# First layer of a two-layer network on one core: Strassen products from the second cycle on, weight sums made in the weight buffer

## The edit

Only cycle 0 stays plain. Cycles 1 to 5 become Strassen cycles, with 84 matmuls where a plain cycle has 96. The twelve weight units of the first layer become twelve "events": event e makes the split blocks and the split sums of one unit right in the weight buffer `wu` of the cycle that follows, and a DMA then keeps all of it in DRAM. The high parts are made by ACT, the sums by DVE, the low parts by POOL (before: by DVE). The sums T1 to T4 of the first third are made while attention ends, and split in cycle 0. Mean, Newton step and normalisation of the second third move: the mean to cycle 4, the Newton step and the scaling by it to the down-projection of g = 1. In all Strassen cycles of both layers, the roundings of the last blocks (C21 and C12 in the first layer, C12 in the second) move behind the copies of M1 of the next cycle, and M2 of unit 1 goes ahead of M6.

In the diff the parts stand in the order constants, SP, POOL, ACT, DVE, PE.

```diff
-SEQUENCE = (("M1", 0), ("M1", 1), ("M2", 0), ("M6", 0), ("M6", 1), ("M5", 0), ("M7", 0), ("M7", 1), ("M2", 1), ("M5", 1),
+SEQUENCE = (("M1", 0), ("M1", 1), ("M2", 0), ("M2", 1), ("M6", 0), ("M6", 1), ("M5", 0), ("M7", 0), ("M7", 1), ("M5", 1),
             ("M4", 0), ("M4", 1), ("M3", 0), ("M3", 1))
...
-PLAIN = CYC1 // NSPAN
-UNITS1, UNITS2 = 2 * PLAIN, NF2 // 2
-STAGES1 = 5
-RAW_IN_CYCLE = {0: (2, 3), 1: (4, 5), 2: (6, 7), 4: (10, 11)}
-SUMS_IN_CYCLE = {0: (0, 1), 1: (2, 3), 2: (4, 5), 3: (8,), 4: (9,), 5: (10, 11)}
-RAW_IN_DOWN, SUMS_IN_DOWN = (8, 9), (6, 7)
-MEAN_CYCLE = {1: 3, 2: 8}
-JOB_SLOTS = [("down", 1)] + [slot for g in range(2, HALVES1) for slot in [("cycle", n) for n in CYCLES_OF[g] if n != PLAIN + 2] + [("down", g)]]
+PER1 = CYC1 // NSPAN
+PLAIN = 1
+UNITS1, UNITS2 = 2 * PER1, NF2 // 2
+EVENTS = UNITS1
+STAGES = 4
+EVENTS_IN_CYCLE = {0: (0, 1), 1: (2, 3), 2: (4,), 3: (7,), 4: (8, 9), 5: (10,)}
+EVENTS_IN_DOWN = {0: (5, 6), 1: (11,)}
+LOADED = PER1 + 1
+MEAN_CYCLE = {1: 4, 2: 8}
+JOB_SLOTS = [("down", 1)] + [slot for g in range(2, HALVES1) for slot in [("cycle", n) for n in CYCLES_OF[g] if n != PER1 + 2] + [("down", g)]]
 JOB = {slot: (UNITS1 + j // 2, ("raw", "sums")[j % 2]) for j, slot in enumerate(JOB_SLOTS)}
...
+        def event_place(e, part, cols):
+            return wu[step_of_event(e) % 2][:, e % 2, part, cols]
...
+            def load_event(e):
+                q = unit_of_event(e)
+                if e < 2:
+                    sp.wait_ge(raw_split, e + 1)
+                elif e < STAGES:
+                    sp.wait_ge(x_done, 2 * NPAIRS)
+                else:
+                    sp.wait_ge(sums_split, e - STAGES + 1)
+                if e == EVENTS - 1:
+                    sp.wait_ge(mean_done, 3)
+                a = 6 * (q // 2) + q % 2
+                load_pieces(stage_of_event(e), w1, a, a + 3, unit_in[e % STAGES])
...
+            def keep_event(e):
+                sp.wait_ge(sums_split, e + 1)
+                q = unit_of_event(e)
+                wait(sp, kept_out[e % 2], 16 * (e // 2))
+                sp.dma_start(kept[q:q + 1].rearrange("a p b n -> (a p) b n"), f32(event_place(e, slice(0, 2), slice(0, RAW + SUMS)))
+                             ).then_inc(kept_out[e % 2], 16)
+                if e + STAGES < EVENTS:
+                    load_event(e + STAGES)
...
+            def event_raw(e):
+                pool.wait_ge(raw_hi, e + 3)
+                nc.gpsimd.tensor_tensor(event_place(e, 1, slice(0, RAW)), stage_of_event(e)[:, 0:RAW],
+                                        f32(event_place(e, 0, slice(0, RAW))), ALU.subtract).then_inc(raw_split, 1)
+            def event_sums(e):
+                pool.wait_ge(sums_hi, e + 1)
+                nc.gpsimd.tensor_tensor(event_place(e, 1, slice(RAW, RAW + SUMS)), stage_of_event(e),
+                                        f32(event_place(e, 0, slice(RAW, RAW + SUMS))), ALU.subtract).then_inc(sums_split, 1)
...
+            def event_raw(e):
+                k = step_of_event(e)
+                act.wait_ge(unit_in[e % STAGES], event_loaded(e))
+                act.wait_ge(multiplied, made_before(k - 1) if k > 1 else 1)
+                wait(act, kept_out[e % 2], 16 * (k - 2))
+                nc.scalar.activation(event_place(e, 0, slice(0, RAW)), stage_of_event(e)[:, 0:RAW], ACT.Copy).then_inc(raw_hi, 1)
+            def event_sums(e):
+                act.wait_ge(s_made, 4 * e + 4)
+                nc.scalar.activation(event_place(e, 0, slice(RAW, RAW + SUMS)), stage_of_event(e), ACT.Copy).then_inc(sums_hi, 1)
...
+            def plain_cycle(n):
+                first, second = EVENTS_IN_CYCLE[n]
                 silu(n, 0, 0)
-                if n == 0:
...
+                    events = EVENTS_IN_CYCLE.get(n, ())
+                    for e in events[0:1]:
+                        event_raw(e)
+                    first = n == CYCLES_OF[g][0]
                     m1_copy(n, 0)
                     m1_copy(n, 1)
+                    for e in events[1:2]:
+                        event_raw(e)
+                    if first_layer(n):
+                        if not first and not plain(n - 1):
+                            hid_high(n - 1, 2, 0)
+                            hid_high(n - 1, 3, 0)
+                        silu(n, 0, 0)
+                        m6_copy(n, 0)
+                        m6_copy(n, 1)
+                        hid_high(n, 0, 0)
+                        if last:
+                            w_down(g, 0)
+                            w_down(g, 1)
+                        if len(events) == 2:
+                            event_sums(events[0])
+                        m7_copy(n, 0)
+                        m7_copy(n, 1)
+                        for e in events[-1:]:
+                            event_sums(e)
+                        if n == CYCLES_OF[1][-1]:
+                            guess(1)
+                        job(("cycle", n))
+                        silu(n, 1, 0)
+                        hid_high(n, 1, 0)
+                        silu(n, 2, 0)
+                        silu(n, 3, 0)
+                        if last:
+                            hid_high(n, 2, 0)
+                            hid_high(n, 3, 0)
+                        continue
+                    if not first:
+                        hid_high(n - 1, 3, 0)
+                        hid_high(n - 1, 3, 1)
                     silu(n, 0, 0)
...
+                if g == 0:
+                    event_raw(EVENTS_IN_DOWN[0][0])
+                    w_down(g, 2)
+                    event_sums(EVENTS_IN_DOWN[0][0])
+                    w_down(g, 3)
+                    event_raw(EVENTS_IN_DOWN[0][1])
+                    w_down(g, 4)
+                    event_sums(EVENTS_IN_DOWN[0][1])
+                    w_down(g, 5)
+                elif g == 1:
+                    event_raw(EVENTS_IN_DOWN[1][0])
+                    w_down(g, 2)
+                    xb_high(1, "B11")
+                    xb_high(1, "B21")
+                    w_down(g, 3)
+                    event_sums(EVENTS_IN_DOWN[1][0])
+                    xb_high(1, "B22")
+                    w_down(g, 4)
+                    xt_high(1, "T2")
+                    xt_high(1, "T1")
+                    w_down(g, 5)
+                    xt_high(1, "T3")
+                    xt_high(1, "T4")
+                    job(("down", g))
+                elif g % 2 == 1 and g + 1 < NHALF:
                     x = (g + 1) // 2
                     xb_high(x, "B11")
...
+            def event_sums(e):
+                stage = stage_of_event(e)
+                dve.wait_ge(raw_split, e + 3)
...
+            t_sum(0, "T4")
...
                     make_c11(n, 0)
                     if first_layer(n):
-                        make_c22(n, 0)
+                        events = EVENTS_IN_CYCLE.get(n, ())
+                        for e in events[0:1]:
+                            event_sums(e)
+                        if not first and not plain(n - 1):
+                            hid_lo(n - 1, 2, 1)
+                            hid_lo(n - 1, 3, 1)
                         make_c11(n, 1)
                         gate(n, 0)
+                        for e in events[1:2]:
+                            event_sums(e)
+                        hid_lo(n, 0, 1)
+                        make_c22(n, 0)
                         make_c22(n, 1)
-                        hid_lo(n, 0, 1)
                         gate(n, 1)
                         hid_lo(n, 1, 1)
-                        if n == MEAN_CYCLE[2]:
-                            take_mean(2)
+                        if n in MEAN_CYCLE.values():
+                            take_mean(1 if n == MEAN_CYCLE[1] else 2)
                         gate(n, 2)
                         make_c12(n, 0)
-                        hid_lo(n, 2, 1)
                         make_c12(n, 1)
                         gate(n, 3)
-                        hid_lo(n, 3, 1)
+                        if last:
+                            hid_lo(n, 2, 1)
...
+                    if g == 1:
+                        for k in range(3):
+                            newton_step(1, k)
+                        normalise_x(1, 0)
+                        normalise_x(1, 1)
+                        event_sums(EVENTS_IN_DOWN[1][0])
+                        normalise_x(1, 2)
+                        normalise_x(1, 3)
...
             def m1(n, u):
-                pe.wait_ge(wu_in[n % 2][u], 16 * ((n - PLAIN) // 2 + 1))
+                if n < LOADED:
+                    pe.wait_ge(raw_split, 2 * (n - 1) + u + 3)
+                else:
+                    pe.wait_ge(wu_in[n % 2][u], 16 * ((n - LOADED) // 2 + 1))
                 x_ready(n, "B11")
                 bank_free(n, "M1", u)
                 multiply(n, u, "M1", "A11", "B11")
             def m6(n, u):
                 x_ready(n, "T2")
+                if n < LOADED:
+                    pe.wait_ge(sums_split, 2 * (n - 1) + u + 1)
```

(77 more changed lines are left out.)

353 lines of the change are left out of this document (156 added, 197 removed).

## The program it belongs to

```python
def _moe_ref(x, w_gate, w_val, w_out, rms_g):      # x: 2304 x 512, d_ff 1536
    rms = np.sqrt(np.mean(x * x, axis=-1, keepdims=True) + 1e-06)
    xn = x / rms * rms_g
    g = xn @ w_gate
    silu = g * (1.0 / (1.0 + np.exp(-g)))
    val = xn @ w_val
    return silu * val @ w_out

def _moe2_ref(x, w_in, w_out):                     # d_ff 2048
    h = x @ w_in
    g = h * (1.0 / (1.0 + np.exp(-h)))
    return g @ w_out
```

## Baseline

| what | value |
|---|---|
| median of the runs | 981.53 us (977.85 to 981.74) |
| profiled execution, its own time | 979.91 us |
| its span in the profile | 977.9 us |
| PE busy | 955.2 us (98%), 6207 matmuls |
| DVE busy | 548.4 us (56%) |
| ACT busy | 487.5 us (50%) |
| POOL busy | 332.6 us (34%) |
| matmuls of up-projections, 128x384 (lines 1913 to 1915) | 3 x 864 |
| mean granted clock, 334 to 349 us | 0.89 |
| mean granted clock, every other stretch looked at from 159 to 520 us | 1.00 |

### Profiler output for the unedited kernel

How to read it: one execution, slowest core, us unless ns; L and a number is a source line. 1 busy time by engine, 2 the same in 40 slices (tenths; PEclk the granted TensorE clock), 3 DMA queues, 4 the chain that set the end, 5 groups by cost and what they waited for, 6 DMA issues and landing times.

```text
span 977.9 us, 16914 instructions
## 1 busy us (share of the span) xinstructions
PE 955.2 (98%) x6207; PEld 882.0 (90%) x6207; DVE 548.4 (56%) x1035; ACT 487.5 (50%) x1084; POOL 332.6 (34%) x306
## 2 busy tenths in 40 slices
PE   8999999999999899999999999999999999999998
PEld 5777778999999899999999999989889899898996
DVE  6899897888586575467551565504725047250331
ACT  6988986453443343543443453715617156171441
POOL 6788785025015434243342342130211302212022
PEclk9999999999999999999999999999999999999999
DMA  7878765777358457558557566351562515725212
GB/s 194 260 212 215 197 183 182 258 265 283 139 228 298 195 184 276 208 196 310 204 215 291 211 238 240 132 208 49 194 258 101 215 72 194 258 81 209 98 37 93
DMA packets 74145, 192.71 MB, mean 197 GB/s; under 512 B 8464, under 2 KB 38928, under 8 KB 67920
## 3 DMA queue, kind: packets, MB, share of 16 engines
q1 hardware_dynamic: 74064, 191.64, 55.7%
HBM read 150.12 MB, written 41.49 MB: 196 GB/s over the span
## 4 chain that ended last, share of the span: by engine, by line
PE 80%; DVE 3%; issue 2%; ACT 1%; DVEq 0%; ACTq 0%
PE banks L1913 19%; PE banks L1915 19%; PE banks L1914 19%; PE banks L2072 7%; PE banks L2071 7%; PE banks L2070 7%; DVE scratch L1602 1%; ACT hid_main L1197 1%; PE banks L1855 1%; DVE scratch L1583 0%; ACT scratch L1159 0%; PE banks L1822 0%; PE banks L1757 0%; DVE scratch L1572 0%; PE banks L1835 0%
## 5 line engine op out<-in xcount | busy, mean ns | idle before, releaser
L1913 PE MATMUL banks<-xb,wu 128*128 128x384 f32 x864 | 290.5, 336 | 11.8 <-ACT scratch L1159 11.8
L1915 PE MATMUL banks<-xb,wu 128*128 128x384 f32 x864 | 289.5, 335 | 0.0
L1914 PE MATMUL banks<-xb,wu 128*128 128x384 f32 x864 | 289.4, 335 | 0.0
L871 POOL TENSOR_TENSOR wd<-stage_d,wd 128x512 fp32r<-128x512 f32 x84 | 116.2, 1389 | 490.8 <-ACT wd L1085 490.8
L1913 PEld LDWEIGHTS banks<-xb,wu 128*128 128x128 f32 x864 | 162.7, 188 | 14.8 <-ACT scratch L1159 14.4
L1914 PEld LDWEIGHTS banks<-xb,wu 128*128 128x128 f32 x864 | 162.6, 188 | 0.2
L1915 PEld LDWEIGHTS banks<-xb,wu 128*128 128x128 f32 x864 | 162.7, 188 | 0.0
L1609 DVE TENSOR_TENSOR hid_main<-scratch,hid_main 128x384 fp32r<-128x384 f32 x144 | 95.8, 672 | 72.8 <-ACT hid_main L1197 69.1
L1085 ACT ACTIVATE wd<-stage_d 128x512 fp32r<-128x512 f32 x84 | 51.6, 630 | 150.3 <-PE banks L2072 106.6
L1197 ACT ACTIVATE hid_main<-scratch 128x384 fp32r<-128x384 f32 x144 | 73.1, 520 | 107.0 <-DVE scratch L1602 106.8
L1913 PE MATMUL banks<-hid_main,wd 128*128 128x384 f32 x288 | 96.4, 335 | 0.1
(11 more groups left out here) (181 smaller groups left out, 1659.1 us busy)
## 6 DMA issues: line engine op xcount, KB each, us to landing
wu<-kept SPq DMA_DIRECT2D x48, 1792.0 KB, 9.9
stage_d<-w SPq DMA_DIRECT2D x84, 256.0 KB, 2.9
kept<-ws SPq DMA_DIRECT2D x14, 1024.0 KB, 5.1
kept<-wu SPq DMA_DIRECT2D x12, 768.0 KB, 4.0
cum_b<-cum_dram SPq DMA_DIRECT2D x30, 256.0 KB, 4.1
kept<-xb SPq DMA_DIRECT2D x6, 1024.0 KB, 5.1
kept<-ws SPq DMA_DIRECT2D x8, 768.0 KB, 6.6
v_sb<-v_p SPq DMA_DIRECT2D x16, 320.0 KB, 3.2
```

Of the source, the lines that this page charges most:

```text
L871: nc.gpsimd.tensor_tensor(wd[:, d % 2, 1, :], stage_d[:, d % 2, :], f32(wd[:, d % 2, 0, :]), ALU.subtract).then_inc(wd_split, 1)
L1913: nc.tensor.matmul(dst, w_hi_part, m_hi, start=start, stop=False, skip_group_check=skip_group_check)
L1914: nc.tensor.matmul(dst, w_hi_part, m_lo, start=False, stop=False, skip_group_check=skip_group_check)
L1915: return nc.tensor.matmul(dst, w_lo_part, m_hi, start=False, stop=stop, skip_group_check=skip_group_check)
```

## Expected

PE was taken to set the time: 981.5 - 10.4 (matmuls) - 11.8 (waits for the copy of M1) - 1.7 (clock) + 7.5 (new waits, including their lower clock) = 965.1 us; predicted 965 us, range 957 to 974 us.

## Timing with the edit

Slower: a run takes 1.2% more time than it did.

The changed kernel takes 991.17 us (median of 4 runs, 990.53 to 992.45) beside 980.23 us of the kernel before (4 runs): a ratio of 1.0116, 95% interval 1.0089 to 1.0142. It is slower by about 11 us, 1.16%, clear of the spread of the runs. The two profiled executions have spans of 990.4 and 977.9 us, 12.5 us apart.

What follows compares the result with a forecast made beforehand.

Steps and rivals of the forecast that it cites:

- 60 matmuls less are worth 10.4 us: Cycles 1 to 5: each gives up 12 matmuls at 0.173 us on PE's path, taking 10.4 us off.
- The waits for the copy of M1 go, 11.8 us, and 1.7 us of lower clock: Strassen cycles: PE's eight waits, 11.8 us, vanish with roundings moved behind the copy and M6 later; 1.7 us of clock too.
- PE waits 5 to 6 us for the banks at the end of the down-projection of g = 1, because DVE has 8.5 us more to do: Down-projection of g = 1: DVE's added work exceeds its 4.14 us spare; with about 1 us lower clock, 6.5 us added.
- One us for small new waits, as the weight sums are only just ready: Weight sums of a cycle: only just ready, POOL making both low parts; 1 us added for small waits.
- The rival: Cycles 1 to 6: one event's chain reaches M6 5 us late each, adding 30 us, 995 us; slower chance 0.05.
- The start of the sum: Whole kernel before the change: 981.5 us, from which the forecast's terms were subtracted and added.

## Looking back

### Why the prediction was wrong

The forecast was 965 us (957 to 974), faster; measured were 991.17 us, slower by 1.16%.

**The main cause.** Making Strassen products in cycles 1 to 5 needs the weight sums one cycle ahead, and the change gives their low parts to POOL. POOL and DVE hold each other up when both subtract: DVE's two low parts of T3 and T4 took 4.90 us instead of 1.82 us, and POOL's low part of the last weight sums 7.60 us instead of 2.41 us. The work behind them in each engine's list came late, and PE, which had not waited at all in the plain cycles, waited 30.4 us in nine places. With those low parts on DVE and no other edit the kernel took 974.57 us, 16.6 us less, though DVE had more to do. How much of this is the mutual slowing, and how much that POOL's list became shorter, was not separated.

The longest wait, 13.25 us for a single piece of the down weights, has a second cause: it was 13.31 us with those low parts on DVE. The piece stood behind token blocks on ACT; and once the weight sums were off POOL, the pieces' own low parts stood there while DVE ran without a gap, 9.83 us for two. With the down pieces of that stage also taken off POOL and moved ahead on ACT, this wait fell to 1.99 and 0.77 us, and the time to 970.05 us.

The trace of before could have warned of it. This is one operation of DVE, first without POOL and then with a subtraction of POOL beside it from 296.40 us:

```profile
295.26 0.94 DVE L1457 TENSOR_TENSOR xb<-x_sb,xb 128x768 fp32r<-128x768 f32 x1
...
297.00 2.05 DVE L1457 TENSOR_TENSOR xb<-x_sb,xb 128x768 fp32r<-128x768 f32 x1
```

**Point by point.**

- *60 matmuls less are worth 10.4 us.* The count holds (6147 for 6207) and so does the pace (233 matmuls in 40 us before and after). The term was right, but it could show only if PE stayed fed.
- *The waits for the copy of M1 go, 11.8 us, and 1.7 us of lower clock.* Right in size. The kernel before, with the moved roundings, M2 of unit 1 ahead of M6 and the new order around them, but no new Strassen cycle, took 963.44 us for 978.68 us: 15.2 us, where 13.5 us were forecast. M2 ahead alone gave nothing (978.69 us). Which of the other moves does it, and so whether the roundings were what held the copy up, is open: with the last roundings put back in the changed kernel, only one of seven waits of the later thirds came back.
- *PE waits 5 to 6 us for the banks at the end of the down-projection of g = 1, because DVE has 8.5 us more to do.* This step failed in mechanism and size. I held the new work of DVE against its spare time before the banks, and did not follow the lists of ACT and POOL through the same stretch. ACT had the fourth piece behind two token blocks, which wait for the Newton step and the scaling, and POOL had it behind the weight sums. PE waited there, 13.25 us, before it ever came to the banks, and for the banks it did not wait at all. None came either where this wait was all but gone (970.05 us). Moving the Newton step out of the stage took 2.9 us off the wait (10.31 us left) and nothing clear of noise off the time (989.82 us).
- *One us for small new waits, as the weight sums are only just ready.* This failed most; the 1 us came from no row. The other eight waits are 30.4 - 13.3 = 17.1 us. I had taken each operation at its price when alone, and looked only at the weight sums. 5.10 us of it stood in cycle 4, where DVE waits for squares that POOL now makes after its low parts. With the squares first this wait went, but waits of 1.82 and 1.65 us came up for it, all waits together stayed at 30.3 us, and the kernel took 989.99 us.
- *The rival* (the chain of a weight unit comes late in each cycle, 995 us, chance 0.05) came near in time, and its 30 us of waits too, but by luck. It had PE wait for the weight sums of a unit ahead of M6, 5 us in each of six cycles. No wait of PE in the trace ends with them. PE waited for copies of M1 and M6, for the square sums, for an activation and for down pieces, from 1.2 to 13.25 us: what was late was the other work in the same lists.
- *The start of the sum.* It was 981.5 us, the median of the runs then known; with the fourth run it is 980.2 us, which takes 1.3 us off the forecast and changes nothing above.

**The sum as measured.** From 977.9 us of span: 10.4 us less for matmuls and 11.8 us less for the copies, 30.4 us more for the new waits, which makes 986.1 us; the profile has 990.4 us. The rest is the lower clock. In the kernel before PE worked at half the clock once, for 3.4 us, which costs 1.7 us. In the changed kernel it did so behind the waits of 3.25, 5.10 and 13.25 us (PE busy, PEld, DVE, ACT, POOL, then the granted clock, DMA share, GB/s):

```profile
190.38:196.29 5.91, 5.91 (x19) 5.91 (x20) 5.67 (x9) 3.52 (x6) 2.56 (x2) 0.50 0.15 52
270.62:274.80 4.18, 4.18 (x13) 4.18 (x14) 3.94 (x10) 1.69 (x3) 0.00 (x0) 0.50 0.02 4
326.22:329.41 3.19, 3.19 (x10) 3.19 (x11) 0.00 (x0) 0.00 (x0) 1.18 (x1) 0.50 1.14 431
```

Half of these 13.3 us is 6.6 us, 4.9 us more than before, and the sum comes to 991.0 us, 0.6 us over the profile; this is not accounted for. Both kernels begin the first up-projection at the same point (156.14 and 156.16 us), so nothing comes from the attention stage.

**Why mending it did not pay.** With the low parts on DVE, the pieces reordered and the Newton step earlier the kernel took 964.94 us, no better than plain cycles with moved roundings (963.44 and 964.65 us in two series). Its trace has 9.0 us of waits after 156 us, against 0.8 us there: 8.2 us of the 10.4 us that 60 matmuls give. The other 2 us are not accounted for; from the first up-projection on both profiles take the same time (807.6 and 807.4 us). Two further sets of shifts in order took waits away and made others (968.77 and 967.75 us). Whether another layout brings the 10.4 us home stays open.

### What to carry to other kernels

Where the matmul engine never waits, the other engines have slack that is worth nothing yet; a change that takes matmuls away spends it, and the price must be read from every list in the stretch, not from one engine's spare time. Follow, for each engine in its order, what the next thing that the matmul engine needs stands behind. And do not price work on POOL by its duration when alone if DVE has a run of two-input operations beside it; prefer DVE for it, at 0.95 us against 1.84 us here, even when DVE looks busier. A change of two parts is worth splitting early: one part here was 15 us faster, and the other hid it.

### What the runs showed of the hardware

- Two-input subtractions of POOL and DVE hold each other up, and the traces show one standing until the other has ended. DVE's 128x768 one takes 0.95 us alone; two of them that began while one of POOL's ran took 2.38 and 2.59 us (from 181.85 us, 4.90 us together), and each ended 0.82 us after POOL's. POOL's 128x512 one takes 1.26 us alone; one that began while DVE ran without a gap took 9.20 us and ended 1.1 us after the last of DVE's run, whose nine instructions beside it kept their 0.95 us each. The next one took 1.27 us. What decides whether the two take turns, as at 183 us, or one holds out for its whole run isn't shown. The Trainium skill, "GPSIMD Engine Reference", key points, says that this engine shares its SBUF interfaces with VectorE and that it contends with DVE instructions that have two SBUF inputs; the trace agrees.
- A one-input copy on DVE was slowed too: 2.16 us for the rounding of the squares beside POOL at 264.53 us, and 0.55 us for the same instruction, at 261.21 us, with POOL's squares moved ahead. It began 0.07 us after a POOL subtraction and ended 0.41 us after that one's end. This trace doesn't show whether its own input or what POOL was doing decides that.
- At the lower level of the clock (1.2 GHz) a matmul of 384 columns starts every 0.32 us, at the higher one (2.4 GHz) every 0.173 us. The length of a wait alone decided neither whether the clock fell nor what that cost. It fell behind a wait of 1.99 us, but not in or behind waits of 2.41 and 2.96 us (the last roundings put back) or of 3.33 us (the down pieces first). In the changed kernel PE worked 5.9 us at the lower level behind a wait of 3.25 us, 4.2 us behind 5.10 us and 3.2 us behind 13.25 us, which costs 3.0, 2.1 and 1.6 us: the longest wait had the cheapest restart. In the kernel before the clock stayed up through a wait of 4.28 us, fell 0.9 us after PE had begun again, and came back 3.4 us later.
- The first up-projection began between 153.8 and 156.2 us in these traces, with the same attention work ahead of it. Differences of up to 2.4 us between two profiled spans should not be explained by the part under study.
